# Attention, gated token mixing and gMLP in one kernel: masks, sums and opening of the attention stage rearranged

**Profile.** How to read it: one execution, slowest core, us unless ns; L and a number is a source line. 1 busy time by engine, 2 the same in 40 slices (tenths; PEclk the granted TensorE clock), 3 DMA queues, 4 the chain that set the end, 5 groups by cost and what they waited for, 6 DMA issues and landing times.

```text
span 435.2 us, 7025 instructions
## 1 busy us (share of the span) xinstructions
PE 414.3 (95%) x2648; PEld 365.1 (84%) x2648; DVE 215.2 (49%) x439; ACT 172.9 (40%) x428; POOL 188.4 (43%) x136
## 2 busy tenths in 40 slices
PE   3879999998999899999999999999999999999996
PEld 2668877886888799999999987887887899999885
DVE  5686778687379951332234656246244213234222
ACT  4556768777279642332241025315223311011220
POOL 3976887776000668866744000000000283442442
PEclk9988999999999899999999999999999999999999
DMA  7553555310000200032000060000002000000222
GB/s 231 219 175 119 186 185 191 118 44 2 2 5 2 90 8 0 2 110 85 0 2 0 7 249 0 2 0 0 2 0 96 0 0 2 0 0 0 96 96 96
DMA packets 9729, 26.34 MB, mean 61 GB/s; under 512 B 1248, under 2 KB 2528, under 8 KB 9696
## 3 DMA queue, kind: packets, MB, share of 16 engines
q1 hardware_dynamic: 8064, 20.66, 14.0%
q0 software_dynamic: 1344, 5.24, 3.4%
q10 hardware_dynamic: 288, 0.00, 0.0%
HBM read 22.76 MB, written 3.15 MB: 60 GB/s over the span
## 4 chain that ended last, share of the span: by engine, by line
PE 77%; issue 10%; DVE 6%; POOL 3%; DMA 2%; ACT 1%; SPq 0%; POOLq 0%
PE ps L1119 21%; PE ps L1121 21%; PE ps L1120 21%; PE ps L1179 5%; PE ps L1139 4%; PE ps L1156 2%; POOL tok_lo L471 2%; PE ps L1194 1%; DVE ps L849 1%; DMA k_raw<-in_k_t 1%; DVE neg_max L855 1%; DMA v_sink<-in_v_s 1%; POOL tok_hi L469 1%; PE ps L1158 1%; DVE den L875 1%
## 5 line engine op out<-in xcount | busy, mean ns | idle before, releaser
L1119 PE MATMUL ps<-tok_hi,zl 128*128 128x384 f32 x192 | 64.8, 338 | 2.1 <-POOL zl L511 2.1
L1121 PE MATMUL ps<-tok_hi,zh 128*128 128x384 f32 x192 | 64.9, 338 | 0.0
L1120 PE MATMUL ps<-tok_lo,zh 128*128 128x384 f32 x192 | 64.8, 338 | 0.0
L570 ACT ACTIVATE probs<-ps,neg_max 128x132 f32<-128x132 f32 (+1 forms) x96 | 35.4, 380 | 25.4 <-DVE neg_max L855 24.2
L1014 DVE TENSOR_TENSOR x_t<-ps,x_t 128x768 f32<-128x768 f32 x16 | 15.3, 958 | 59.1 <-PE ps L1121 59.0
L511 POOL TENSOR_TENSOR zl<-cos_sb,zh 128x768 fp32r<-128x768 f32 x8 | 19.2, 2405 | 47.7 <-ACT zh L687 47.7
L1119 PEld LDWEIGHTS ps<-tok_hi,zl 128*128 128x128 f32 x192 | 36.6, 191 | 2.6 <-POOL zl L511 2.6
L543 POOL DMA_DIRECT2D wo_raw<-in_moe_w_out x1 | 0.8, 788 | 86.0 <-PE ps L1121 86.0
L1121 PEld LDWEIGHTS ps<-tok_hi,zh 128*128 128x128 f32 x192 | 36.5, 190 | 0.0
L1120 PEld LDWEIGHTS ps<-tok_lo,zh 128*128 128x128 f32 x192 | 36.5, 190 | 0.0
L538 POOL TENSOR_TENSOR vl<-vn_sb,vh 128x768 fp32r<-128x768 f32 x8 | 19.6, 2445 | 37.2 <-ACT vh L737 37.2
(11 more groups left out here) (147 smaller groups left out, 1105.3 us busy)
## 6 DMA issues: line engine op xcount, KB each, us to landing
tok_raw<-in_w_tok SPq DMA_DIRECT2D x6, 768.0 KB, 7.0
v_raw<-in_v_p SPq DMA_DIRECT2D x8, 384.0 KB, 3.0
out<-o_sb SPq DMA_DIRECT2D x12, 256.0 KB, 2.0
k_raw<-in_k_t SPq DMA_DIRECT2D x7, 394.0 KB, 5.6
q_raw<-in_q_t SPq DMA_DIRECT2D x7, 384.0 KB, 4.4
sp_raw<-in_w_sp SPq DMA_DIRECT2D x3, 768.0 KB, 6.1
in_raw<-in_moe_w_in POOLq DMA_DIRECT2D x1, 2048.0 KB, 8.4
th_raw<-in_moe_w_theta POOLq DMA_DIRECT2D x1, 1024.0 KB, 7.3
```

Of the source, the lines that this page charges most:

```text
L570: act.activation(probs[m % 4][:, cols, h], s_ps[m % 2][:, h, cols], ACT.Exp, bias=neg_max[:, m % 2, h:h + 1], accum_out=sums[:, m % GT, h: ...
L1119: pe.matmul(dst, w_lo, m_hi, start=first, stop=False)
L1120: pe.matmul(dst, w_hi, m_lo, start=False, stop=False)
L1121: return pe.matmul(dst, w_hi, m_hi, start=False, stop=last)
```

**Timings so far.**

- time, median of 3 runs: 433.18 us (432.98 to 434.25)
- the profiled execution, its own time: 437.05 us
- its span in the profile: 435.2 us
- TensorE matmul busy: 414.3 us (95%)
- VectorE busy: 215.2 us (49%)
- ScalarE busy: 172.9 us (40%)
- GpSimd busy: 188.4 us (43%)

**Computes.**

```python
# q, k, v: (2, 8, 768, 64) float32
scores = scale * np.matmul(q, k.transpose(0, 1, 3, 2))
pos = np.arange(S)
is_sink = pos[None, :] < int(n_sink)
rel = pos[:, None] - pos[None, :]
in_window = (rel >= 0) & (rel < int(window))
keep = is_sink | in_window
scores = np.where(keep, scores, -1000000000.0)
scores = scores - np.max(scores, axis=-1, keepdims=True)
a = np.exp(scores)
a = a / (np.sum(a, axis=-1, keepdims=True) + 1e-09)
attn = np.matmul(a, v)
# then, with x = attn laid out as (2, 768, 512):
theta = x @ w_theta
y = w_tok_r @ (x * cos(theta)) + w_tok_i @ (x * sin(theta))   # over tokens
u = x + y;  x2 = u + max(u @ w_ch, 0)
# then a gMLP on x2: w_in, layer norm of one half, w_spatial over tokens, gate, w_out
```

**Modification.**

- The addition of 1e-9 to the sums moves from VectorE to ScalarE (`total`); VectorE keeps the reciprocal.
- The check of `n_sink` and `window` (`limits`) moves from behind group 3 to between the first rests of q and k and the first maxima.
- The order of the first groups is written out step by step for TensorE, VectorE and ScalarE.
- The rest of the second part of the first keys is made by GpSimd, not VectorE.
- The two masks that TensorE added as products become predicated copies of a large negative constant that stands in PSUM: for i = 0 a copy of its own, for i = 1 four more columns in the copy that folds.
- GpSimd splits the first two tiles of the token weights behind the last pair of heads; the load of theta's weights goes out from SyncE's queue.

`tri_r` has 132 columns now, `OUT_AT` is 2 * FOLD = 264, and the bias tiles, the bfloat16 identity and their semaphores are gone.

```diff
@@ -40,6 +39,7 @@
 K_COLS = P + (TILES - 1) * STEP
 K_ROOM = -(-4 * K_COLS // 32) * 32
 FOLD = P + SINKS
+OUT_AT = 2 * FOLD
 FIRST_Q = (slice(0, 2 * P), slice(2 * P, SEQ))
 FIRST_K = (slice(0, P + STEP), slice(P + STEP, K_COLS))
 SCALE = 1.0 / math.sqrt(HD)
@@ -388,13 +384,16 @@
             sp.dma_start(q_raw_1[:, :], q_t[1, 0, :, :]).then_inc(s_qk_1, 16)
             sp.dma_start(k_raw_1[:, :], k_t[1, 0, :, :]).then_inc(s_qk_1, 16)
             load_v(0, 1)
-            sp.wait_ge(s_first_lo, 4)
+            sp.wait_ge(s_first_lo, 3)
+            sp.wait_ge(s_first_k, 1)
             load_tok(0)
             for no in range(2, 2 * PAIRS):
                 n, b = divmod(no, 2)
                 if no > 2:
                     sp.wait_ge(s_split, 5 * (no - 1))
                 load_qk(n, b)
+                if no == 3:
+                    sp.dma_start(th_raw[:, :, :], w_theta.rearrange("(c p) n -> p c n", p=P)).then_inc(s_th_raw, 16)
                 if no <= TILES:
                     load_tok(no - 1)
                 sp.wait_ge(s_pv, (no - 1) * TILES)
@@ -485,18 +481,21 @@
                 pool.tensor_tensor(th_lo[:, c, :], th_raw[:, c, :], th_hi[:, c, :].bitcast(F32),
                                    ALU.subtract).then_inc(s_th_w, 1)
 
+            pool.wait_ge(s_first_hi, 4)
+            pool.tensor_tensor(k_lo[0][:, FIRST_K[1]], k_raw[:, FIRST_K[1]], k_hi[0][:, FIRST_K[1]].bitcast(F32),
+                               ALU.subtract).then_inc(s_first_k, 1)
             v_steps(0, 0)
             split_pair(1, 1)
             v_steps(1, 1)
-            split_tok(0)
-            for no in range(2, 2 * PAIRS):
+            for no in range(2, 2 * PAIRS - 1):
                 split_pair(no, no % 2)
                 v_steps(no, no % 2)
-                if no == 2:
-                    pool.dma_start(th_raw[:, :, :], w_theta.rearrange("(c p) n -> p c n", p=P)).then_inc(s_th_raw, 16)
-                    split_tok(1)
-                elif no < 3 + KC:
+                if 3 <= no < 3 + KC:
                     split_theta(no - 3)
+            split_pair(2 * PAIRS - 1, 1)
+            for tile in range(2):
+                split_tok(tile)
+            v_steps(2 * PAIRS - 1, 1)
 
 
             pool.iota(g_rel[:, :], pattern=[[-1, SEQ]], base=0, channel_multiplier=1,
@@ -595,17 +594,26 @@
                 act.wait_ge(s_tr, u + 1)
                 act.activation(x_t[:, n, row * P:(row + UNIT) * P], tr_ps, ACT.Copy).then_inc(s_xt, 1)
 
+            def total(u):
+
+                _, row = place(u)
+                act.wait_ge(s_exp, 2 * UNIT * (u + 1))
+                if u >= 1:
+                    act.wait_ge(s_rden, u)
+                act.activation(den[:, :, :], sums[:, row:row + UNIT, :], ACT.Copy, bias=DEN_EPS).then_inc(s_den, 1)
+
             def group(g):
 
                 if g % 2 == 0 and g >= 6:
                     copy_x((g - 6) // 2)
-                for m in (2 * g, 2 * g + 1):
-                    exps(m)
-                if g % 2 == 1 and g >= 3:
+                exps(2 * g)
+                if g % 2 == 0:
+                    total((g - 2) // 2)
+                exps(2 * g + 1)
+                if g % 2 == 1:
                     copy_o((g - 3) // 2)
-                if g >= 1:
-                    for m in (2 * g - 2, 2 * g - 1):
-                        copy_pt(m)
+                for m in (2 * g - 2, 2 * g - 1):
+                    copy_pt(m)
 
             act.dma_start(lims_i[:, 0:2], n_sink.partition_broadcast(P)).then_inc(s_lims, 16)
             act.dma_start(lims_i[:, 2:4], window.partition_broadcast(P)).then_inc(s_lims, 16)
@@ -613,13 +621,20 @@
                 act.wait_ge(s_qk_first[part], 32)
                 act.activation(q_hi[0][:, q_cols], q_raw[:, q_cols], ACT.Copy, scale=SCALE).then_inc(s_first_hi, 1)
                 act.activation(k_hi[0][:, k_cols], k_raw[:, k_cols], ACT.Copy).then_inc(s_first_hi, 1)
-            for g in range(GROUPS - 2):
+            exps(0)
+            exps(1)
+            copy_pt(0)
+            exps(2)
+            copy_pt(1)
+            exps(3)
+            for g in range(2, GROUPS - 2):
                 group(g)
             act.wait_ge(s_general, 2)
             by_general = act.value_load(general[0:1, 0:1])
             for g in range(GROUPS - 2, GROUPS):
                 group(g)
             copy_x(UNITS - 3)
+            total(UNITS - 1)
             act.wait_ge(s_split, 5 * (2 * PAIRS - 1))
             act.wait_ge(s_pv, (2 * PAIRS - 1) * TILES)
             act.wait_ge(s_xt, UNITS - 2)
@@ -798,31 +813,29 @@
         @block.vector
         def _(dve):
             dve.memset(banks[2][:, :, :], 0.0).then_inc(s_clear, 1)
-            dve.wait_ge(s_ident, 2)
+            dve.memset(s_ps[0][:, :, OUT_AT:OUT_AT + P], -NEG).then_inc(s_clear, 1)
+            dve.memset(s_ps[1][:, :, FOLD + P:2 * FOLD], -NEG).then_inc(s_clear, 1)
             dve.wait_ge(s_iota, 2)
-            dve.tensor_scalar(tri_r[:, :], col[:, :], line[:, 0:1], None, ALU.is_le).then_inc(s_mask, 1)
+            dve.tensor_scalar(tri_r[:, 0:P], col[:, :], line[:, 0:1], None, ALU.is_le).then_inc(s_mask, 1)
+            dve.tensor_scalar(tri_r[:, P:FOLD], col[:, 0:SINKS], line[:, 0:1], None, ALU.is_gt).then_inc(s_mask, 1)
             dve.tensor_scalar(tri_c[:, :], col[:, :], line[:, 0:1], None, ALU.is_ge).then_inc(s_mask, 1)
-            dve.tensor_scalar(line[:, 1:2], line[:, 0:1], float(HD), float(-HD), ALU.is_ge, ALU.mult).then_inc(s_mask, 1)
-            dve.tensor_scalar(keep[:, :], col[:, :], float(SINKS), None, ALU.is_lt).then_inc(s_mask, 1)
-            dve.wait_ge(s_mask, 3)
-            dve.tensor_tensor(line[:, 2:3], line[:, 1:2], line[:, 0:1], ALU.add).then_inc(s_mask, 1)
+            dve.tensor_scalar(later[:, :], col[:, :], line[:, 0:1], None, ALU.is_gt).then_inc(s_mask, 1)
             dve.wait_ge(s_mask, 4)
-            dve.tensor_tensor(keep[:, :], keep[:, :], tri_r[:, :], ALU.max).then_inc(s_mask, 1)
+            dve.scalar_tensor_tensor(unseen[:, :], col[:, :], float(SINKS), later[:, :], ALU.is_ge, ALU.mult).then_inc(s_mask, 1)
             dve.wait_ge(s_mask, 5)
-            dve.tensor_scalar(turned[:, :], col[:, :], line[:, 2:3], NEG, ALU.is_ge, ALU.mult).then_inc(s_mask, 1)
-            dve.wait_ge(s_mask, 6)
-            dve.tensor_scalar(bias_0[:, :], keep[:, :], NEG, -NEG, ALU.mult, ALU.add).then_inc(s_bias, 1)
-            dve.wait_ge(s_mask, 7)
-            dve.tensor_scalar(bias_1[:, :], turned[:, :], -NEG, None, ALU.add).then_inc(s_bias, 1)
-
-            def first_low(part):
-
-                q_cols, k_cols = FIRST_Q[part], FIRST_K[part]
+
+            def first_low_q(part):
+
+                cols = FIRST_Q[part]
                 dve.wait_ge(s_first_hi, 2 * part + 1)
-                dve.scalar_tensor_tensor(q_lo[0][:, q_cols], q_raw[:, q_cols], SCALE, q_hi[0][:, q_cols].bitcast(F32), ALU.mult,
+                dve.scalar_tensor_tensor(q_lo[0][:, cols], q_raw[:, cols], SCALE, q_hi[0][:, cols].bitcast(F32), ALU.mult,
                                          ALU.subtract).then_inc(s_first_lo, 1)
-                dve.wait_ge(s_first_hi, 2 * part + 2)
-                dve.tensor_tensor(k_lo[0][:, k_cols], k_raw[:, k_cols], k_hi[0][:, k_cols].bitcast(F32),
+
+            def first_low_k():
+
+                cols = FIRST_K[0]
+                dve.wait_ge(s_first_hi, 2)
+                dve.tensor_tensor(k_lo[0][:, cols], k_raw[:, cols], k_hi[0][:, cols].bitcast(F32),
                                   ALU.subtract).then_inc(s_first_lo, 1)
 
             def limits():
@@ -843,15 +856,20 @@
             def maxima(m):
 
 
-                cols = slice(0, P)
-                if m % TILES:
-                    dve.wait_ge(s_sc, 2 * m + 2)
-                    dve.copy_predicated(s_ps[m % 2][:, :, 0:P], tri_r[:, :].bitcast(I32).unsqueeze(1).broadcast_to([P, 2, P]),
-                                        s_ps[m % 2][:, :, FOLD:FOLD + P]).then_inc(s_fold, 1)
-                    dve.wait_ge(s_fold, diagonals(m))
+                i = m % TILES
+                cols, source, mask = slice(0, P), FOLD, tri_r
+                if i == 0:
+                    source, mask = OUT_AT, unseen
+                elif i == 1:
+                    cols = slice(0, FOLD)
+                width = cols.stop
+                dve.wait_ge(s_sc, 2 * m + 2)
+                dve.copy_predicated(s_ps[m % 2][:, :, cols], mask[:, cols].bitcast(I32).unsqueeze(1).broadcast_to([P, 2, width]),
+                                    s_ps[m % 2][:, :, source:source + width]).then_inc(s_fold, 1)
+                dve.wait_ge(s_fold, m + 1)
+                if i:
                     cols = slice(0, FOLD)
                 for h in range(2):
-                    dve.wait_ge(s_sc, 2 * m + h + 1)
                     dve.tensor_reduce(neg_max[:, m % 2, h:h + 1], s_ps[m % 2][:, h, cols], AX.X, ALU.max,
                                       negate=True).then_inc(s_max, 1)
 
@@ -870,15 +888,14 @@
 
```

(94 more changed lines are left out.)

**Forecast.** It took TensorE, nearly always busy, to bound the attention stage, with VectorE busy about 75% of it. The terms 2.3 + 2.4 + 2.3 + 4.0 = 11.0 us off 433.18 gave about 422.5 us, range 417 to 428.

**Outcome.** The kernel now needs 0.7% less time.

The changed kernel took 431.54 us (median of 11 runs) against 434.25 us for the kernel before in the same 11 rounds: a ratio of 0.993 with an interval of 0.9909 to 0.9951, faster by some 2 to 4 us. Forecast were 11 us. One of the eleven executions of the changed kernel took 463.87 us at a granted clock of 0.857, and the ratio leaves it out.

A forecast was written before the change was run, and what follows sets the result against it.

The forecast's parts named there:

- the wait at the limits check: Attention stage: the check between two VectorE groups causes most of TensorE's 3.5 us of waits for probs; gain 2.3 us.
- the reduced clock behind it: TensorE between 30 and 40 us, granted 0.70 of full: 2.4 us go if the wait before it goes.
- the waits for x that go when the addition leaves VectorE: Attention stage: TensorE waits 3.2 us for the normalised x; with the sums' addition on ScalarE, 2.3 us of it go.
- the mask products: Attention stage: 4.0 us of products leave TensorE; VectorE gets eight more predicated copies, 3.4 us.
- The opening: First groups written out, early limits ahead of the first maxima, keys' rests on GpSimd: counted as zero.
- The token splits: Moved token splits on GpSimd fill its waits for v: counted as zero.
- The strongest way to the other side: New gaps in the opening keep TensorE's clock low 10 us more, VectorE becomes the bound: 435 us; chance of slower 0.04.

**Why the prediction was wrong.**

The forecast was 422.5 us, 11.0 us off the median of 433.18 us, from four terms: 2.3 us for the wait at the limits check, 2.4 us for the reduced clock behind it, 2.3 us for the waits for x that go when the addition leaves VectorE, 4.0 us for the mask products. Measured were 431.54 us, a ratio of 0.993.

**The step that failed: "On ScalarE the addition is short; I take 2.3 us of the 3.2."** The addition is short, 210 ns, but it brought an order with it. It writes the single buffer `den`, so it must wait until VectorE has taken the reciprocal of the unit before. That reciprocal stands at the end of VectorE's group, behind two diagonal products that themselves wait for TensorE's transposes (9.1 us in all). The addition stands in the middle of ScalarE's group, ahead of the odd step's exponentials, which TensorE's next scores need. So the engines, which had run side by side, ran one after another in every second group: ScalarE waited 15.6 us in ten pieces for the reciprocal, and TensorE 8.1 us in eleven pieces for probs. This is the main cause of the measured outcome: with two buffers for the sums and nothing else changed the kernel took 423.95 us and TensorE's wait fell to 0.5 us, 7.6 us less than with one. The addition moved alone onto the kernel before made it slower, 440.24 us against 434.61; with two buffers it made it faster, 431.7 us against 435.05. Moving ScalarE's addition behind the exponentials and copies of its group (424.73 us) or VectorE's reciprocal ahead of the diagonal products (425.26 us) cured it as well. The forecast weighed busy time, 8.8 us off VectorE and little onto ScalarE (2.5 us measured). The diff had the missing piece in plain sight: a new wait of one engine, in the middle of its order, for something at the end of another engine's order.

**What was right: the sum without that wait.** With it gone (two buffers for the sums) the full change had a ratio of 0.9748, 0.0252 of 434.6 us or 11.0 us. That the 11.0 comes out to the tenth is luck: one term came as forecast, two came smaller, one that was put at zero came above it, and a part of the 11.0 us is clock. Executions of one kernel differ by 2 to 4 us with the clock that was granted over them. At full clock were four of six with two buffers (423.23 to 424.18 us) and, at 0.999, one of thirteen of the kernel before (433.09 us); between these the gain is 9.5 us, and between executions at 0.995 and 0.996 it is 8.8 us. The terms follow by ratios first, and then by executions of like granted clock:

- The addition off VectorE, forecast 2.3 us: alone and with two buffers its ratio was 0.9928, 3.1 us with an interval of 2.0 to 4.3; at like clock 2.0 to 2.7 us. The size of the gain was right; what it was tied to was missing.
- The limits check with the clock behind it, forecast 2.3 + 2.4 = 4.7 us: 3.6 us when moved early on the kernel before (431.14 us). At like clock it was about 2.0 us, so the wait was nearly as forecast and the clock's part, some 1.6 us, smaller. Put back in the kernel with two buffers it cost 2.5 us (426.03 us), 1.2 to 1.7 at like clock. The granted clock between 29 and 36 us was 0.52 in the profiled execution of the kernel before and stayed at 1.00 when the check was moved, but also when the check stood late in the kernel with two buffers: whether a wait of 2.1 us there brings the lower clock hangs on something that stays open. And the forecast read that clock off an execution of 437.05 us, where it stood at half until 36 us, and took its cost off a median of 433.18; executions of the kernel before took 433.09 us at a granted clock of 0.999 and 436.91 us at 0.987, so part of what it took off was not in the median.
- The masks, forecast 4.0 us, the busy time of the products: 2.5 us alone (432.44 us), 2.9 us when put back as products in the kernel with two buffers (427.26 us), 2.1 to 3.0 at like clock. The products did hold TensorE 0.48 us for each pair of heads, as a stretch of scores took 1.38 us with them and 0.90 without. But in the first pair they ran in time in which TensorE waits for probabilities anyway: without them that wait was 1.5 us and not 0.3, and the first product with v came 0.46 us later. Alone on the kernel before, a further 0.8 us went into the limits check, where TensorE's longest wait was 2.9 us and had been 2.1.
- The opening, forecast zero: putting the old order back in the kernel with two buffers for the sums cost 1.7 us by ratios (425.9 us), with intervals that overlap, but 0.7 us between the profiled executions of like clock. Its first product with v starts at 15.8 us and not at 13.6, its last at 101.7 and not at 101.1. Not zero, it seems, but under 1 us more likely than over.
- The token splits, forecast zero: 424.19 against 423.95 us, no difference.

**The strongest way to the other side, as forecast, did not come.** It was new gaps in the opening at a low clock and VectorE as the bound. The granted clock was 1.00 throughout the attention stage of the kernel after, in its profiled execution, and VectorE was busy 73.61 us of the first 110 and not 79.29. The loss came from an order of waits, not from load or clock: with one buffer for the sums the executions at a granted clock of 1.00 took 430.89 to 431.54 us, with two 423.23 to 424.18.

**What to carry to other kernels.**

When an operation moves to another engine, write down what it now waits for, where that stands in the other engine's order, and what stands behind it in its own: a wait in the middle of one group for the end of another engine's group makes the engines take turns. A second buffer of 32 bytes per partition, or a place at the end of the group, gave back here the 7 to 8 us that an operation of 210 ns had cost. Terms read off one profiled execution should be taken off that execution's time; where it stands above the median, part of the gain in it, above all what hangs on the granted clock, is not there to be won in the median run. And a difference of 1 or 2 us between two kernels should be read between executions of like granted clock before it is put down to the edit.

**What the runs showed of the hardware.**

An operation of VectorE on a few numbers can take as long as what GpSimd is just doing. In the kernel before the addition on 128x8 took 159 ns at the least and 1,692 ns at the most; the timeline of its VectorE and of its GpSimd around 62 us:

```profile
62.48 1.69 DVE L875 TENSOR_SCALAR den<-sums 128x8 f32<-128x8 f32 x1
64.20 0.20 DVE L877 RECIPROCAL rden<-den 128x8 f32<-128x8 f32 x1
```

```profile
62.26 1.88 POOL L462 TENSOR_TENSOR k_lo<-k_raw,k_hi 128x788 fp32r<-128x788 f32 x1
64.09 1.82 POOL L464 TENSOR_TENSOR q_lo<-q_raw,q_hi 128x768 fp32r<-128x768 f32 x1
```

The addition ends at 64.17, when GpSimd's subtraction ends (64.14). The reciprocal that follows, under GpSimd's next subtraction, takes its 0.20 us all the same; of twelve none took over 204 ns. So not every small operation is held, and the conversion of the four limits, 0.16 us in the changed kernel where GpSimd was idle, took 2.90 us under two of them when the check stood late in the kernel with two buffers. There is luck in it: in the kernel before, the check took 1.39 us for the conversion and 1.72 us for one operation behind it, in the kernel with the masks alone changed 1.82 and 1.73 us for two that followed it. The Trainium skill, "SBUF — State Buffer", section "Who interferes with whom", states that VectorE and GpSimd share one pair of ports as an exclusive lock, which `tensor_scalar` and casts can need, and that ScalarE waits for nobody. The trace agrees in what it shows: the addition takes 204 to 220 ns on ScalarE in all twelve places, whatever GpSimd does (212 ns at 56.93 us, under a subtraction from 56.76 to 58.64 us). That is a good reason to move such an operation, and with the second buffer it was worth 3.1 us here, 2.0 to 2.7 at like clock.
